# A mixture of experts on one core: the down product of the second expert in seven block products instead of eight

## The diff under test

Only the second expert of the first batch (`QE = 1`) is changed in its form; its neighbours change in their order of work.

- `quad_expert` runs the expert's up groups as before and then `down_groups` with stage -1: two groups of output columns, seven products each, over four inner blocks. Its weight tiles are the ones that the second batch already loads (`down`, now also with n from -4 to -1).
- For it VectorE and ScalarE keep and split h blocks and their sums as in the second batch (`kept_sums`, `sum_high`), and `drain_group` multiplies by the gate and adds to `x`.
- Weight sums: GpSimd makes those of down tiles -4 and -3, VectorE those of -2 and -1. VectorE also makes the sums of five tiles during the drains of the first expert, of the tiles of up groups 8 and 9 between the down sums of the second expert, and of two tiles in the third expert.
- The third expert takes the second one's fold tile, so it splits two; the order of pieces, of slots and of the engines' work in the second and the third expert is new (`quad_scalar`, `quad_gpsimd`, `quad_vector`, `later_scalar`, `later_gpsimd`). The sums of tile -4 lie in the gate's buffer, those of tile -1 in `b_sum`.

```diff
+QE = 1
+Q0 = QE * KF // 2
+QUADS = KF // 2
...
+QUAD_PARTS = tuple((m, p) for m in range(DOWNS) for p in ((0, 2, 1, 3) if m == 0 else range(len(PARTS))))
+QUAD_PARTS += ((2, 0), (3, 0), (2, 1), (2, 2), (2, 3), (3, 1), (3, 2), (3, 3))
...
-            if e:
+            if e == QE:
+                order += [("up", g + 3)] + [("down", j - QUADS) for j in range(QUADS)]
+                order += [("up", g + 4), ("up", g + 5), ("up", g + 6)]
+                continue
+            if e == QE + 1:
+                order += [("up", g + 3)] + [("out", n + j) for j in range(4)] + [("fold", QE)]
+            elif e:
...
+    QUAD_RING = 5 * QE + 4
+    BY_VECTOR = 5 * QE - 1
+
     @staticmethod
     def slot_at(r):
-        return (r + 2) % 3
+        return (r + 2 + (QUADS if r >= 5 * QE + 4 else 0)) % 3
+
+    def stored_before(self, s, r):
+        return 32 * sum(self.slot_at(q) == s for q in range(r))
+
+    @staticmethod
+    def kept_group(i):
+        return i % UPS < 4 * E and (i >= UPS or i // KH == QE)
...
-    def up_sums(self, pool, r):
-
-        nc = self.nc
+    def up_sums(self, eng, r, on=None):
+
+        on = self.nc.gpsimd if on is None else on
         a11, a12, a22, a21, s1, s2, s4 = self.up_quarters(r)
-        self.wait_raw(pool, *self.user(r))
+        self.wait_raw(eng, *self.user(r))
         if r:
-            pool.wait_ge(self.a_sum_low, r)
-        nc.gpsimd.tensor_tensor(s1, a21, a22, ALU.add).then_inc(self.a_step, 1)
-        pool.wait_ge(self.a_step, 4 * r + 1)
+            eng.wait_ge(self.a_sum_low, r)
+        if r == self.QUAD_RING:
+            eng.wait_ge(self.dn_low, self.part_count(-2, 3))
+        on.tensor_tensor(s1, a21, a22, ALU.add).then_inc(self.a_step, 1)
+        eng.wait_ge(self.a_step, 4 * r + 1)
         from_, less = (a11, a21) if self.user(r)[0] == "up" else (a21, a11)
-        nc.gpsimd.tensor_tensor(a21, from_, less, ALU.subtract).then_inc(self.a_step, 1)
-        nc.gpsimd.tensor_tensor(s2, s1, a11, ALU.subtract).then_inc(self.a_step, 1)
-        pool.wait_ge(self.a_step, 4 * r + 3)
-        nc.gpsimd.tensor_tensor(s4, a12, s2, ALU.subtract).then_inc(self.a_step, 1)
+        on.tensor_tensor(a21, from_, less, ALU.subtract).then_inc(self.a_step, 1)
+        on.tensor_tensor(s2, s1, a11, ALU.subtract).then_inc(self.a_step, 1)
+        eng.wait_ge(self.a_step, 4 * r + 3)
+        on.tensor_tensor(s4, a12, s2, ALU.subtract).then_inc(self.a_step, 1)
...
+    def wait_quad_product(self, act, r, p):
+        if self.QUAD_RING <= r < self.QUAD_RING + 3:
+            act.wait_ge(self.dn_product, self.dn_count((r - self.QUAD_RING + 1) // 2 - DOWNS, p))
 
     def up_raw_high(self, act, r):
         nc, s = self.nc, self.slot_at(r)
         if r >= 3:
             before, i = self.user(r - 3)
-            if before == "up":
+            if self.QUAD_RING <= r < self.QUAD_RING + 3:
+                self.wait_quad_product(act, r, 4)
+            elif before == "up":
                 act.wait_ge(self.p3, i + 1)
-            act.wait_ge(self.split_stored[s], 32 * (r // 3))
+            act.wait_ge(self.split_stored[s], self.stored_before(s, r))
...
+        if n < 0:
+            return {-4: self.gate, -3: self.a_sum, -2: self.a_sum, -1: self.b_sum}[n][:, 0:3 * QUART]
...
+        if n == -4:
+            eng.wait_ge(self.drained, 8 * QE)
+        elif n == -3:
+            eng.wait_ge(self.a_sum_low, self.QUAD_RING)
+        elif n == -2:
+            eng.wait_ge(self.dn_low, self.part_count(-3, 3))
+        elif n == -1:
+            eng.wait_ge(self.t_low, self.low_count(Q0 + KH - 1, T3))
+            eng.wait_ge(self.t_made, self.t_count(Q0 + KH - 1, T4))
+        elif n >= 2:
...
+    def quad_expert(self, pe):
+        for i in range(Q0, Q0 + KH):
+            if i > Q0:
+                self.product4(pe, i - 1)
+                self.product3(pe, i - 1)
+            else:
+                self.product1(pe, i)
+            self.product6(pe, i)
+            self.product5(pe, i)
+            self.product2(pe, i)
+            self.product7(pe, i)
+            if i < Q0 + KH - 1:
+                self.product1(pe, i + 1)
+        self.down_groups(pe, -1, Q0 + KH - 1)
...
+    def quad_scalar(self, act):
+        between = ((), ()), ((), ()), (QUAD_PARTS[0:2], QUAD_PARTS[2:4]), (QUAD_PARTS[4:5], QUAD_PARTS[5:8])
+        for g in range(KH):
+            i = Q0 + g
+            self.snap(act, i)
+            if g:
+                self.kept_high(act, i - 1, 22)
+                self.kept_high(act, i - 1, 21)
+                self.keep_h11(act, i - 1)
+                if g == 1:
+                    self.up_high(act, self.ring(Q0 + 3))
+                for m, p in between[g][0]:
+                    self.down_high(act, m - QUADS, p)
+                self.sum_high(act, i - 1, T1)
+                self.sum_high(act, i - 1, T2)
+            self.kept_high(act, i, 11)
+            if g:
+                self.sum_high(act, i - 1, T3)
+                self.sum_high(act, i - 1, T4)
+            for m, p in between[g][1]:
+                self.down_high(act, m - QUADS, p)
+        self.kept_high(act, i, 22)
+        self.kept_high(act, i, 21)
+        self.keep_h11(act, i)
+        self.gate_load(act, QE)
+        self.down_snap(act, -DOWNS)
+        for b in (T1, T2, T3, T4):
+            self.sum_high(act, i, b)
+        for m, p in QUAD_PARTS[8:]:
+            self.down_high(act, m - QUADS, p)
+        self.down_snap(act, 1 - DOWNS)
+        for n in range(2):
+            self.up_high(act, self.QUAD_RING + n)
+
+    def later_scalar(self, act):
+        n, i0 = QE + 1, Q0 + KH
+        for g in range(KH):
+            self.snap(act, i0 + g)
+            if g:
+                self.group_high(act, i0 + g - 1)
+                if g < 3:
+                    self.out_high(act, "out", 4 * n + g - 1)
+            self.h11_high(act, i0 + g)
+            if g == 0:
+                self.gate_load(act, n)
+                self.up_high(act, self.ring(i0 + 2))
+            if g == 1:
+                self.up_high(act, self.ring(i0 + 3))
+            if g >= 2:
+                self.out_high(act, "out", 4 * n + g)
+        self.up_high(act, self.ring_fold(QE))
+        self.group_high(act, i0 + 3)
+        self.up_high(act, self.ring_fold(n))
+        for g in range(4, 7):
+            self.up_high(act, self.ring(i0 + g))
...
+    def quad_gpsimd(self, pool):
+        r = self.ring(Q0 + 3)
+        self.down_sums(pool, -4)
+        self.up_raw_low(pool, r)
+        self.sums_low(pool, Q0, T1, T2, T3)
+        self.up_sums_low(pool, r)
+        self.down_sums(pool, -3)
+        self.parts_low(pool, -1, 0, 2)
+        self.sums_low(pool, Q0 + 1, T1, T2, T3)
+        self.parts_low(pool, -1, 2, 4)
+        self.sums_low(pool, Q0 + 2, T1, T2, T3)
+        self.parts_low(pool, -1, 4, 8)
+        self.sums_low(pool, Q0 + 3, T2, T1, T3)
+        self.parts_low(pool, -1, 8, 16)
+        for n in range(2):
+            self.up_low(pool, self.QUAD_RING + n)
+
+    def later_gpsimd(self, pool):
+        n, i0 = QE + 1, Q0 + KH
+        self.up_low(pool, self.ring(i0 + 2))
+        self.up_low(pool, self.ring(i0 + 3))
+        for j in range(4):
+            self.out_low(pool, "out", 4 * n + j)
+        self.fold_split(pool, QE)
+        self.fold_split(pool, n)
+        for g in range(4, 7):
+            self.group_split(pool, i0 + g)
...
+        if n == QE - 1:
+            for r in range(self.BY_VECTOR, self.QUAD_RING - 1):
+                self.up_sums_low(pool, r)
+                self.up_raw_low(pool, r)
+            return
...
+    def drain_group(self, dve, j, c):
+
+        nc, d = self.nc, j + DOWNS
+        half = 0 if c % 10 == 1 else 1
+        gate = self.gate[:, half * TT:(half + 1) * TT]
+        to = x_block(d + (DOWNS if c > 20 else 0), half)
+        to = self.x[:, to:to + TT]
+        bank = self.bank[{11: 3 * d, 21: 3 * d + 1, 12: 3 * d + 2, 22: 6 + d}[c]][:, 0:TT]
+        if c == 11:
+            dve.wait_ge(self.gate_loaded, 16 * (QE + 1))
+            dve.wait_ge(self.dn_product, self.dn_count(j, 2))
+        else:
+            dve.wait_ge(self.dn_sum, self.sum_count(j, f"c{c}"))
+        nc.vector.tensor_tensor(bank, bank, gate, ALU.mult).then_inc(self.dn_scaled, 1)
+        dve.wait_ge(self.dn_scaled, 8 * (QE - 1) + 4 * d + DRAINS.index(c) + 1)
+        dve.wait_ge(self.drained, 8 * QE)
+        nc.vector.tensor_tensor(to, bank, to, ALU.add).then_inc(self.drained, 1)
...
+    def quad_vector(self, dve):
+        vector = self.nc.vector
+        self.add_u2(dve, Q0)
+        for g in range(KH):
+            self.kept_sums(dve, Q0 + g, g < KH - 1)
+        for j in (-2, -1):
+            self.down_sum(dve, j, "u2")
+            if j == -2:
+                self.t4_split_low(dve, Q0 + KH - 1)
+            self.drain_group(dve, j, 11)
+            if j == -2:
+                self.down_s1_s3(dve, vector, -2)
+            self.down_sum(dve, j, "u3")
+            if j == -2:
```

(99 more changed lines are left out.)

74 lines of the change are left out of this document (42 added, 32 removed).

## What the kernel has to compute

```python
x = attention(q, k, v)                       # (1536, 512)
p = domain_probs / (domain_probs.sum(-1, keepdims=True) + 1e-09)
for e in range(4):                           # w1[e] (512, 1024), w2[e] (1024, 512)
    h = np.maximum(x @ w1[e], 0.0)
    out += p[:, e:e + 1] * (h @ w2[e])
a = out @ moe2_w1; b = out @ moe2_w2         # (512, 1024) each
y = ((a * b) @ w3) @ w_out                   # folded: w3 @ w_out is formed first
```

## The kernel as it stood

| what | value |
|---|---|
| median of three timed runs | 780.13 us (779.99 to 780.54) |
| profiled execution, own time | 781.03 us |
| profiled span | 779.2 us |
| TensorE (PE) busy | 773.3 us, 99% |
| VectorE (DVE) busy | 493.6 us, 63% |
| ScalarE (ACT) busy | 340.8 us, 44% |
| GpSimd (POOL) busy | 545.9 us, 70% |
| chain that ended last | PE 95%, DVE 2%, ACT 2%, issue 1% |

### Profiler output for the unedited kernel

One profiled execution on the slowest core, in us unless ns is written; L12 is line 12 of the kernel. 1 busy time (PEld: TensorE's weight loads), 2 busy tenths in 40 slices (PEclk: granted clock), 3 DMA queues, 4 the chain that ended last, 5 costly groups with the idle time before them and its releaser, 6 DMA issues.

```text
span 779.2 us, 14362 instructions
## 1 busy us (share of the span) xinstructions
PE 773.3 (99%) x4738; PEld 752.3 (97%) x4738; DVE 493.6 (63%) x1067; ACT 340.8 (44%) x733; POOL 545.9 (70%) x512
## 2 busy tenths in 40 slices
PE   9999999999999999999999999999999999999998
PEld 8788889999999999999999999999999999999998
DVE  6888878414524633634888759359569569687752
ACT  5578794424422531532544427227227227333320
POOL 3589997797893894798598748848848838943330
PEclk9999999999999999999999999999999999999999
DMA  9935557777684584665259992582582582458773
GB/s 326 380 113 205 190 177 304 278 288 266 250 303 163 203 322 186 228 249 238 114 230 381 364 371 96 161 281 66 159 287 68 160 280 70 136 163 303 261 253 116
DMA packets 70764, 175.12 MB, mean 225 GB/s; under 512 B 8080, under 2 KB 23584, under 8 KB 70688
## 3 DMA queue, kind: packets, MB, share of 16 engines
q1 hardware_dynamic: 68176, 168.74, 60.8%
q10 hardware_dynamic: 2448, 5.38, 2.0%
q0 software_dynamic: 64, 0.03, 0.1%
HBM read 115.89 MB, written 58.22 MB: 223 GB/s over the span
## 4 chain that ended last, share of the span: by engine, by line
PE 95%; DVE 2%; ACT 2%; issue 1%; ACTq 0%; DVEq 0%
PE bank L50 30%; PE bank L52 29%; PE bank L51 29%; PE bank L698 2%; PE bank L679 2%; PE bank L665 2%; ACT pr L531 1%; DVE pr L606 1%; PE bank L243 1%; PE bank L257 0%; DVE bias L429 0%; DVE pt L570 0%; ACTq L177 0%; ACT fold_mt_h L160 0%; DVE bias_w L427 0%
## 5 line engine op out<-in xcount | busy, mean ns | idle before, releaser
L50 PE MATMUL bank<-bh,ah 128*128 128x384 f32 x672 | 225.2, 335 | 0.3 <-issue 0.3
L52 PE MATMUL bank<-bh,al 128*128 128x384 f32 x672 | 224.5, 334 | 0.0
L51 PE MATMUL bank<-bl,ah 128*128 128x384 f32 x672 | 224.5, 334 | 0.0
L50 PEld LDWEIGHTS bank<-bh,ah 128*128 128x128 f32 x672 | 126.1, 188 | 1.5 <-DVE sl L2739 0.6
L51 PEld LDWEIGHTS bank<-bl,ah 128*128 128x128 f32 x672 | 126.2, 188 | 0.0
L52 PEld LDWEIGHTS bank<-bh,al 128*128 128x128 f32 x672 | 126.1, 188 | 0.0
L50 PE MATMUL bank<-sh,ah 128*128 128x384 f32 (+1 forms) x340 | 113.2, 333 | 0.0
L52 PE MATMUL bank<-sh,al 128*128 128x384 f32 (+1 forms) x340 | 113.1, 333 | 0.0
L51 PE MATMUL bank<-sl,ah 128*128 128x384 f32 (+1 forms) x340 | 113.1, 333 | 0.0
L50 PE MATMUL bank<-hh,w2h 128*128 128x384 f32 x256 | 85.5, 334 | 0.0
L51 PE MATMUL bank<-hl,w2h 128*128 128x384 f32 x256 | 85.5, 334 | 0.0
(11 more groups left out here) (192 smaller groups left out, 1592.4 us busy)
## 6 DMA issues: line engine op xcount, KB each, us to landing
raw<-weights SPq DMA_DIRECT2D x56, 512.0 KB, 3.6
splits<-ah SPq DMA_DIRECT2D x28, 896.0 KB, 4.1
splits<-al SPq DMA_DIRECT2D x28, 896.0 KB, 6.4
ah<-splits SPq DMA_DIRECT2D x96, 256.0 KB, 4.0
al<-splits SPq DMA_DIRECT2D x96, 256.0 KB, 4.8
k<-k SPq DMA_DIRECT2D x8, 704.0 KB, 5.8
v<-v SPq DMA_DIRECT2D x8, 704.0 KB, 4.9
ah<-splits SPq DMA_DIRECT2D x32, 128.0 KB, 4.2
```

Of the source, the lines that this page charges most:

```text
L50: nc.tensor.matmul(out, wh, xh, start=start, stop=False, skip_group_check=adds_on)
L51: nc.tensor.matmul(out, wh, xl, start=False, stop=False, skip_group_check=adds_on)
L52: return nc.tensor.matmul(out, wl, xh, start=False, stop=stop, skip_group_check=adds_on)
```

## On the chip

The kernel now needs 0.69% more time.

| | before | after |
|---|---|---|
| median of the timed runs | 780.34 us (779.99 to 781.51) | 786.16 us (784.81 to 786.56) |
| ratio to before | | 1.0069, 95% interval 1.0051 to 1.0086 |
| span of the profiled run | 779.2 us | 783.0 us |
| TensorE: matmuls, busy time | 4738, 773.3 us | 4714, 771.4 us |

The change made the kernel 5.8 us slower (0.7%). The profiled run of after is the fastest of its four (784.81 us, mean granted clock 1.000). The three others took 786.12 to 786.56 us at a mean clock of 0.997.

The account below looks back on a forecast made before the run. TensorE was taken to bound the kernel where the change acts. 780.1 us, less 4.1 us for 24 matmuls saved, plus 0.3 us for short waits, gave 776.3 us, range 775.8 to 777.8.

Parts of the forecast that it names:

- the saving: Second expert's down part: 168 matmuls instead of 192, 24 fewer at 0.171 us, all on TensorE's path, 4.1 us.
- the term for waits: Short TensorE waits because VectorE stands in line behind GpSimd's low parts; 0.3 us allowed in all.
- places of short waits: First expert's drains, between the down sums, before the third expert's first groups; 0.3 us allowed for them together.
- VectorE has 38.7 us of idle time before its drains: First batch: VectorE's drains leave it 38.7 us idle before them, so four sums per moved tile have room.
- The new stage has about the same GpSimd work as the second batch: Second batch runs this form without a wait, GpSimd at 26.49 of 28 us in its down half; new stage similar.
- The rival: In-order VectorE queue holds up drains or down sums in three or four places; TensorE waits about 5 us, 781 us; slower 0.04.

## Review

### Why the prediction was wrong

**Main cause of the outcome.** Seven block products instead of eight save TensorE 24 matmuls, 4.1 us, but the new helpers make it wait in four places, which cost 8.4 us by the count of matmuls in the profiled execution (49 fewer in 80 us, at 0.171 us). The two large ones are independent: (A) 2.9 us at the end of the first expert's drains, where VectorE makes weight sums ahead of its last drains, and (B) 3.4 us in the up groups of the second expert, most of it (2.8 us) where a copy on ScalarE waits for GpSimd's low parts of h sums. The small ones are (C) 1.4 us in the second expert's down products and (D) 0.7 us in the third expert's first groups. The net of 4.3 us is near the 3.8 us that separate the two profiled executions (781.03 and 784.81 us). Of the other 2.0 us of the 5.8 us between the medians, 1.4 us go with a lower clock, told below, and 0.7 us are the distance of the first of these executions from its own median (780.34 us). With the five tiles' sums back on GpSimd the kernel took 782.5 us instead of 786.2; with one down tile's sums cut to 8 columns besides, 780.0 us; with the sums of four down tiles and four up tiles and one low part cut to 8 columns, 777.0 us, against 780.7 before.

**Right: the saving.** The forecast took 192 - 168 = 24 matmuls at 0.171 us, all on TensorE's path. With those sums cut the kernel was 3.64 us faster than the one before, with 0.9 us still lost in one window. That loss is a price of the form in this stage, which the forecast put at nothing: twice a weight load of TensorE waited 0.4 us for VectorE's sum of h blocks, which frees a bank. The runs show no larger one in banks or drains.

**Wrong: the term for waits, 0.3 us.** It measured 8.4 us in the profiled execution. The forecast named the drains of the first expert, the stretch between the down sums and the third expert's first groups as places of short waits, and said why (VectorE would stand in line behind GpSimd's low parts). Those are A, C and D, 2.9 + 1.4 + 0.7 us, so there the places and the kind of wait were right and the size was not. B it did not name. Two steps led to the 0.3 us.

*VectorE has 38.7 us of idle time before its drains, so there is room for the weight sums.* That row was read over 195 to 300 us and counts 14 drains of the second and the third expert. The first expert's eight drains, to which the five tiles were moved, have less, in the kernel before:

```profile
L2448 DVE TENSOR_TENSOR x<-bank,gate 128x384 f32<-128x384 f32 x8 | 4.2, 556 | 24.8 <-PE bank L52 24.8
```

And it was idle time ahead of an instruction that waits for TensorE, in a queue that works in order. Sums placed behind such a drain can't use it. VectorE stood 8.57 us at the first drain with the next tile's sums behind it; then the chain VectorE, ScalarE, GpSimd took 6.8 us a tile, as one buffer of sums is shared, and the fifth tile ended at 183.7 us, with three drains and a sum for TensorE behind it. Making the second tile's sums before the first drain, with no work taken away, ended the chain at 179.4 us and removed the 2.60 us wait; the kernel took 783.0 us. The sums were dear as well: 1.43 and 1.40 us for two of them while GpSimd worked on the raw quarters, 0.42 us once GpSimd's two low parts changed places. That alone brought only 0.6 us of the wait, so the contention is real but secondary. The Trainium skill (SBUF — State Buffer, "Who interferes with whom") says that a VectorE instruction with two SBUF inputs contends with a GpSimd instruction that reads SBUF; the trace agrees, 1.43 against 0.41 us.

*The new stage has about the same GpSimd work as the second batch, which runs this form without a wait.* The total says nothing of when it falls due. In the second batch GpSimd is busy 13.74 of 29 us in an expert's up half (505 to 534 us of the trace before; columns: window, length, then busy us of TensorE, its weight loads, VectorE, ScalarE and GpSimd) and heavy only in the down half.

```profile
505.00:534.00 29.00, 29.00 (x169) 29.00 (x168) 18.75 (x37) 10.90 (x24) 13.74 (x16) 1.00 0.69 234
```

In the new stage the tile of up group 7 and the sums of two down tiles fall into the up half: 18.31 of 20 us from 195 to 215 us. The kernel before had 17.18 of 20 us there without harm, since GpSimd only prepared later weights and VectorE split the h blocks. Now GpSimd's low part of T3 must be ready before ScalarE may copy the first product two groups later, and it came at 207.5 us. Taking some 2.1 us out of GpSimd's queue ahead of it gave TensorE 2.1 us back.

**Open: the small places.** C and D together are seven times the 0.3 us allowed for all waits. With the sums of weight tiles cut to 8 columns both stretches are full, 146 of 146 and 118 of 117 matmuls. Which sums cause which of these waits was not taken apart. A fifth wait (E) shows at 306 to 309 us, at the start of the fourth expert, once A is gone: TensorE waits 0.4 to 0.5 us for a copy that stands on ScalarE behind a weight tile whose sums GpSimd finished late, and 4 or 5 matmuls (0.7 to 0.9 us) are lost. With the five tiles' sums back on GpSimd and one down tile's sums cut, the kernel was therefore only level with the one before: 26 matmuls were still missing, 4.4 us against 4.1 saved.

**The rival** that was named, tile sums on VectorE that hold up drains and down sums for about 5 us and 781 us in all, was the right kind for place A, but it did not have GpSimd's lateness in the up half, nor the clock.

**The last 1.4 us: the clock.** The profiled execution of the changed kernel, at a mean clock of 1.000, took 784.81 us, the three others, at a mean clock of 0.997, took 786.12 to 786.56 us. With the two low parts of GpSimd exchanged, the profile shows what such a fall costs: after a wait of 1.99 us the granted clock went to 0.50 (1.2 of 2.4 GHz), and eleven matmuls started 0.28 to 0.32 us apart instead of 0.173, 1.6 us in all. That the three executions of the changed kernel had a fall of this kind is inferred from the size and the mean clock; where it lay is not shown. It need not be the wait of 2.60 us: with that wait gone (the five tiles' sums back on GpSimd) executions at a mean clock of 0.997 still occurred, 782.87 and 783.94 us, against 781.33 to 782.50 us at 1.000.

### What to carry to other kernels

Idle time of an in-order engine is room only if the new work stands ahead of the instruction that waits; look at what each idle gap ends with, and put the work before that instruction. When a form is copied from another stage, compare the helpers' load half by half with the time at which each result is needed, not in total. Where the main engine is 99% busy, every wait is paid in full, and sometimes again in its clock, so a saving of 4 us needs all new waits to stay well below that.

### What the runs showed of the hardware

- VectorE's sum of two SBUF operands (128x256, fp32) took 0.42 us alone and 1.39 to 1.43 us while GpSimd ran a subtraction with two SBUF operands; GpSimd's own pair went from 2.54 to 2.73 us. VectorE's pieces with one operand in a bank of PSUM took 0.55 to 0.57 us beside the same kind of GpSimd work (202.0 to 204.5 us) and 0.55 us with GpSimd idle.
- A wait of TensorE costs more than its entry: at 225.00 us the list has 0.18 us, yet the matmul started 0.52 us after the one before it instead of 0.173, 0.35 us lost.
- A wait of 1.99 us between dense matmuls was followed, 1.6 us after its end, by 0.50 of the clock for eleven matmuls in one execution; a wait of 2.60 us in another was not.
